# Three idle identity products ahead of every turning of q on TensorE

## What was changed

Ahead of the four transposes of every step, and behind their waits, TensorE multiplies the identity with itself three times (128 x 128 float32, 128 columns each), into the first 384 columns of bank 2, which the transposes then overwrite. In the loop, one semaphore step (`settled`) is added ahead of them. Nothing reads the products.

```diff
     LAG_T = 1
+    WARM = 3
...
                     pe.wait_ge(qp_made, o + 1)
                     wait(pe, qt_kept, o)
+                    settled(p)
+                    for n in range(WARM):
+                        mm(ps[:, 2, 128 * n:128 * n + 128], ident[:], ident[:], start=True, stop=True)
                     for jj in range(2):
                         for hp1 in range(2):
                             at = 128 * (2 * jj + hp1)
                             last = nc.tensor.transpose(ps[:, 2, at:at + 128], qp[:, u % J % 2, jj, 128 * hp1:128 * hp1 + 128], ident[:])
                     last.then_inc(pe_qt, 1)
```

## The program it belongs to

```python
# attention: q, k, v of shape (8, 8, 576, 64)
kv = np.einsum('bhsd,bhse->bhde', k, v)
out = np.einsum('bhsd,bhde->bhse', q, kv)
rms = np.sqrt(np.mean(out * out, axis=-1, keepdims=True) + 1e-06)
attn = out / rms * g_norm                     # then (tokens, 8 heads * 64)
# experts: w1 (8, 512, 1024), w2 (8, 1024, 512)
logits = x @ w_gate + modality_bias[modality_id]
e_idx = np.argmax(logits, axis=1)
gate_w = softmax(logits)[token, e_idx]
out[mask] = gate_w[mask, None] * (np.maximum(x[mask] @ w1[e], 0.0) @ w2[e])
# feed-forward: w_gate, w_val (512, 1536), w_out (1536, 512)
gate = 1.0 / (1.0 + np.exp(-(x @ w_gate)))
return (gate * (x @ w_val)) @ w_out
```

## Baseline

| | before |
|---|---|
| time, median of 3 runs | 1461.81 us (1461.43 to 1463.0) |
| profiled execution: its own time | 1463.01 us |
| profiled execution: span | 1461.2 us |
| TensorE busy in the span | 1375.5 us (94%) |
| ScalarE busy in the span | 438.2 us (30%) |
| VectorE busy in the span | 900.8 us (62%) |
| first and last start of a turning's transpose | 15.5 and 138.7 us |

### Its profile

One profiled execution on the slowest core, in us unless ns is written; L12 is line 12 of the kernel. 1 busy time (PEld: TensorE's weight loads), 2 busy tenths in 40 slices (PEclk: granted clock), 3 DMA queues, 4 the chain that ended last, 5 costly groups with the idle time before them and its releaser, 6 DMA issues.

```text
span 1461.2 us, 25145 instructions
## 1 busy us (share of the span) xinstructions
PE 1375.5 (94%) x8290; PEld 1132.7 (78%) x8291; DVE 900.8 (62%) x1491; ACT 438.2 (30%) x744; POOL 297.9 (20%) x352
## 2 busy tenths in 40 slices
PE   4776799999999999998999999999999999999997
PEld 4665678778888888776788888888878888888886
DVE  2577877787577775456855566555665556655551
ACT  3665222122222232245422223222232223321131
POOL 0054354444444444122010000100001001010011
PEclk8787799999999999999999999999999999999999
DMA  9893366767567657399974440844408444044420
GB/s 344 306 361 125 103 198 191 212 217 208 154 190 212 202 175 179 104 309 327 318 210 180 151 152 29 227 162 152 166 17 238 151 152 168 12 180 151 151 79 29
DMA packets 132437, 262.70 MB, mean 180 GB/s; under 512 B 20200, under 2 KB 85736, under 8 KB 126208
## 3 DMA queue, kind: packets, MB, share of 16 engines
q1 hardware_dynamic: 72928, 200.20, 40.9%
q10 hardware_dynamic: 48224, 31.71, 8.2%
q0 software_dynamic: 11200, 29.69, 6.2%
HBM read 179.44 MB, written 51.73 MB: 158 GB/s over the span
## 4 chain that ended last, share of the span: by engine, by line
PE 77%; DVE 7%; DMA 7%; issue 4%; ACT 2%; SPq 1%; DVEq 1%; ACTq 0%; POOL 0%; POOLq 0%
PE ps L1765 31%; PE ps L1745 16%; PE ps L1567 13%; PE ps L1553 12%; DMA mixes<-mix 3%; PE ps L1591 1%; DMA vt<-in_v 1%; PE ps L1533 1%; DMA st<-mixes 1%; PE ps L1619 1%; DVE mix L1386 1%; PE ps L1777 1%; SPq L583 0%; DVE ew L1045 0%; ACT sq L771 0%
## 5 line engine op out<-in xcount | busy, mean ns | idle before, releaser
L1765 PE MATMUL ps<-a_hi,st 128*128 128x512 f32 x1344 | 421.5, 389 | 2.2 <-DMA st<-mixes 1.9
L1765 PEld LDWEIGHTS ps<-a_hi,st 128*128 128x128 f32 x1344 | 252.3, 188 | 56.1 <-DMA st<-mixes 2.3
L1745 PE MATMUL ps<-wo,shi 128*128 128x512 f32 x816 | 254.8, 394 | 7.3 <-DVE slo L1430 6.5
L1765 PE MATMUL ps<-a_lo,st 128*128 128x512 f32 x672 | 261.4, 389 | 0.0
L1567 PE MATMUL ps<-ew,hhi 128*128 (+1 forms) x640 | 199.7, 393 | 7.6 <-DVE hlo L1233 7.5
L1553 PE MATMUL ps<-ew,xhi 128*128 (+1 forms) x640 | 200.9, 395 | 2.1 <-DVE xlo L1151 2.1
L1745 PEld LDWEIGHTS ps<-wo,shi 128*128 128x128 f32 x816 | 154.1, 190 | 43.7 <-DVE slo L1430 5.6
L744 POOL DMA_INDIRECT out<-ot,out_tok x36 | 36.0, 1000 | 722.8 <-ACT ot L913 717.6
L1745 PE MATMUL ps<-wo,slo 128*128 128x512 f32 x408 | 161.0, 395 | 0.0
L1567 PEld LDWEIGHTS ps<-ew,hhi 128*128 128x128 f32 x640 | 121.3, 190 | 34.8 <-issue 9.5
L1765 PEld LDWEIGHTS ps<-a_lo,st 128*128 128x128 f32 x672 | 126.1, 188 | 26.2
(11 more groups left out here) (242 smaller groups left out, 1818.2 us busy)
## 6 DMA issues: line engine op xcount, KB each, us to landing
st<-mixes SPq DMA_DIRECT2D x48, 1792.0 KB, 7.2
raw<-in_moe_w SPq DMA_DIRECT2D x64, 512.0 KB, 5.0
hq<-h ACTq DMA_DIRECT2D x160, 128.0 KB
mixes<-mix SPq DMA_DIRECT2D x24, 512.0 KB, 9.2
xg<-xs ACTq DMA_DIRECT2D x146, 64.0 KB
kt<-in_k SPq DMA_DIRECT2D x8, 1152.0 KB, 9.4
vt<-in_v SPq DMA_DIRECT2D x8, 1152.0 KB, 11.9
qt<-in_q SPq DMA_DIRECT2D x8, 1152.0 KB, 7.9
```

What stands on the lines that cost most here:

```text
L1745: last = mm(ps[:, 4 + m, :], s[:, rows], wo[f // 2][:, w, f % 2], start=(f == 0 and w == 0 and s is shi[slot]), stop=(f == GC - 1 and s is ...
L1765: last = mm(bank_of(f, idx), st[f % 2][:, at:at + 128], x[:, idx, k, :], start=(k == 0 and w == 0 and x is a_hi), stop=(k == 1 and w == 1))
```

## Measured

About level: a run takes 0.45% more time than it did.

With the three products ahead of every turning the kernel took 1466.76 us (median of 8 runs, 1466.27 to 1468.45); the kernel before took 1460.76 us in the runs beside them (median of 8, 1458.57 to 1463.34). The ratio is 1.0045 with a 95% interval of 1.0033 to 1.0058: 6.0 us slower by the medians. The profiled execution took 1466.57 us and has a span of 1464.7 us.

What follows compares the result with a forecast made beforehand. The prediction took a chain of waits between TensorE and ScalarE in the attention stage as the bound; 12 to 13 us of added products on the path, less 6 us of returned clock, gave +6 to +7 us: 1468 us, between 1457 and 1480.

Steps and rivals of the forecast that it cites:

- The direction and the sum: Whole kernel: slower by +6 to +7 us, 1468 us, with a chance of 0.62 for slower.
- No single engine sets the pace of the stage: Attention stage: TensorE busy 14.3 to 16.8 us of each 20, ScalarE 9.7 to 14.7, DMA engines nearly full; waits alternate.
- a delay at its end reaches the end of the kernel: After the attention stage: routing and a full TensorE follow, so most of a delay at the stage's end reaches the kernel's end.
- The products' own time: Ahead of every turning: 0.225 us for 128 columns, 0.68 us for three products, 24 us for 36 steps.
- They fill no wait for the PSUM bank: Behind both waits of the turning: products fill no wait for bank 2 (only 5.1 us in total) and lengthen every hand-over.
- The clock's return: Attention stage: some 15 of 36 steps gain 0.45 us on turnings, about as much elsewhere; 13 us at best, 6 counted.
- About half of each on the path: Attention stage: 12 to 13 of the products' 24 us and 6 of the clock's 13 us were counted as on the path.
- The way to the other side: Attention stage: clock stays up throughout, products vanish in existing idle time; 8 us gained, 1454 us; chance of faster 0.18.

## Review

### Why the prediction was right

The main cause: three identity products ahead of every turning of q take more of TensorE's time than the higher clock gives back. Over the 36 steps, products and turnings took 51.9 us where the turnings alone had taken 28.1 us; the output and key-value products gave back 9.0 us; of the 15 us that remain, 6.0 us reached the end. With three products the kernel took 1466.76 us against 1460.76 us (ratio 1.0045), with six 1475.09 us against 1460.69 us (1.0087); with one it took 1459.08 us against 1460.94 us (0.9983), no loss. Neither the semaphore step (1459.97 us with it alone, 0.9996) nor the last four steps (0.9992 with the products there alone) carry the cost.

- **The direction and the sum, +6 to +7 us and 1468 us.** Right: +6.0 us by the medians, 1466.76 us.
- **No single engine sets the pace of the stage, and a delay at its end reaches the end of the kernel.** The first half fits: TensorE was busy for 99.2 of the first 150 us before and for 110.9 us with the change, while the stage ended only 6.4 us later. That the DMA engines are nearly full holds for the first of the three stretches that the prediction read (a share of 1.05), and less for the others (0.84 and 0.76). The second half is shown best by six products: the last copy of turned q started at 139.45 us before, 145.88 us with the change and 155.59 us with six products, and from there to the end took 1321.8, 1318.8 and 1321.0 us. So a delay of 16.1 us lengthened the span by 15.4 us, and one of 6.4 us by 3.5 us, in single executions.
- **The products' own time, 0.68 us a step, 24 us in all.** Near: product and turning together take 1.30 us at the high clock against 0.59 us before, so 0.71 us a step and 26 us over 36 steps. Two errors cancelled: the products take 0.86 us a set, but the turning behind them fell from 0.59 to 0.44 us at the same clock.
- **They fill no wait for the PSUM bank that they share with the turning, and lengthen the hand-over to ScalarE.** Shown: TensorE's wait for the bank stayed at 4.9 us (5.1 before), and ScalarE's wait for the turning grew from 8.1 to 20.8 us.
- **The clock's return: 15 slow steps, 13 us at best, 6 us of it on the path.** The clock came up as supposed: 0.79 to 0.92 over the first 150 us, and over the whole execution 0.979 to 0.983 in all eight runs, against 0.967 to 0.975 in 46 runs of the kernel before. In the trace 15 steps were slow before and 5 with the change. Ten turnings at 0.45 us and the 9.0 us of the output and key-value products make 13.5 us, an estimate from the two traces, and about what the prediction had at best. How much of that reached the end was not isolated. A return to the end is made likely by the runs with one product: four of them with a granted clock of 0.979 to 0.981 took 1454.44 to 1456.29 us, the other eight, with 0.973 to 0.977, took 1457.21 to 1466.21 us. That shows that clock and time go together, not which of them leads. Narrow products, 8 columns on a quarter of the array, left the clock low (0.76 over the first 150 us) and cost 7.9 us.
- **About half of each on the path.** By the prediction, 24 us less 13 us leave 11 us, and half of that is 5.5 us, near its +6 to +7 us. In the traces 15 us were left, and 6.0 us by the medians or 6.6 us by the ratio, 0.40 to 0.44 of them, reached the end; with six products it was 0.39 of 32.7 us. So the net time was somewhat larger and the share smaller than supposed, and that the sum came out to the microsecond is in part luck. There is no fixed share: with one product TensorE's time rose by 2.3 us and nothing was lost, and from one product to three 8 to 9 us were. Why one is free was not settled beyond this: at one product a step is dearer by 0.31 us where the clock was high and cheaper by 0.14 us where the product brings it up.
- **The way to the other side: the clock stays up and the products vanish in idle time, 8 us gained.** The clock half nearly came true (5 slow steps were left), the other half did not: idle time of TensorE ahead of the output products fell from 11.1 to 2.1 us and took up part of the products, not all. The 8 us were not worked out from rows. One product came nearest to it, with a ratio of 0.9983 (0.9969 to 0.9998).

### What to carry to other kernels

Work that is only there to hold TensorE's clock has to be priced as a sum: its own time in the step that others wait for, less what the same step saves at the higher clock; here three products cost 0.71 us a step where the clock was high already, 0.26 us where they raised it and 1.41 us where it stayed low. Try the smallest dose first: one product cost nothing, and going from one to three raised the mean clock of the first 150 us from 0.86 to 0.92 and made the kernel 8 to 9 us slower. And fewer columns are not a cheap filler: sets of three products of 8 columns on one quarter of the array took 0.30 to 0.48 us at the high clock, left the clock low and cost more (7.9 us) than the full products (6.6 us by the ratio).

### What was not expected of the hardware

- Six instructions of 8 columns on one quarter of the array took 0.48 us at the high clock, where 16 of them over four quarters took 0.41 us, both behind idle time. Directly behind other products the six took 0.30 us.
- The turning of four blocks took 0.59 us at the high clock behind products of 64 x 64, those that were added with 8 columns among them, and 0.44 us behind one, three or six products of 128 x 128. So it is not enough that something stands ahead of it; why the full-size product helps is not shown.
- The clock of the stage scatters between executions. Over the first 150 us it was 0.79 in the profile of the kernel before, and 0.83 in that of the kernel with the semaphore step alone, with 85.8 against 90.1 us of busy time in the turnings, output and key-value products. But the clock of the whole execution lies at 0.967 to 0.972 in the runs of the one and 0.967 to 0.974 in those of the other, so the step did not raise it. Runs of the kernel before lie between 1455.65 and 1464.99 us in one group of 23, and so a gain below 0.2% (as with one product) needs many runs.
